# Attention into a routed MoE into a gated product: early work on w3, the token dispatch and both ends of the MoE reordered

**Profile.** How to read it: one execution, slowest core, us unless ns; L and a number is a source line. 1 busy time by engine, 2 the same in 40 slices (tenths; PEclk the granted TensorE clock), 3 DMA queues, 4 the chain that set the end, 5 groups by cost and what they waited for, 6 DMA issues and landing times.

```text
span 757.1 us, 14246 instructions
## 1 busy us (share of the span) xinstructions
PE 715.5 (95%) x4536; PEld 608.9 (80%) x4537; DVE 322.5 (43%) x833; ACT 190.5 (25%) x512; POOL 208.0 (27%) x222
## 2 busy tenths in 40 slices
PE   5999999998799999999999879999999999999995
PEld 3666666776678888888888679899899998998994
DVE  4888888892464444445454511211211112112111
ACT  4777777523122000000012032112012122121210
POOL 6333433376345000000027052212222222222221
PEclk9999999999899999999999989999999999999998
DMA  5455433369354100010105220110100200100001
GB/s 169 123 172 201 143 104 124 126 223 346 88 194 147 64 14 28 14 28 14 28 19 189 84 80 34 40 45 1 69 15 1 84 0 14 69 0 29 14 1 42
DMA packets 28742, 60.13 MB, mean 79 GB/s; under 512 B 7841, under 2 KB 7841, under 8 KB 28705
## 3 DMA queue, kind: packets, MB, share of 16 engines
q1 hardware_dynamic: 20448, 35.48, 14.9%
q10 hardware_dynamic: 5344, 14.68, 5.6%
q0 software_dynamic: 2912, 9.48, 3.3%
HBM read 44.12 MB, written 11.57 MB: 74 GB/s over the span
## 4 chain that ended last, share of the span: by engine, by line
PE 84%; DVE 5%; POOL 4%; issue 4%; DMA 1%; ACT 1%; DVEq 0%; SPq 0%; POOLq 0%; ACTq 0%
PE bank4and L1131 5%; PE bank4and L1133 5%; PE bank4and L1132 5%; PE bank0and L1396 5%; PE bank6and L1133 4%; PE bank6and L1131 4%; PE bank0and L1398 4%; PE bank0and L1397 4%; PE bank6and L1132 4%; PE bank2and L1398 4%; PE bank2and L1396 4%; PE bank2and L1397 4%; PE bank0and L1131 4%; PE bank0and L1133 4%; PE bank0and L1132 4%
## 5 line engine op out<-in xcount | busy, mean ns | idle before, releaser
L539 POOL TENSOR_TENSOR wall<-stage,wall 128x2048 fp32r<-128x2048 f32 (+1 forms) x10 | 46.0, 4599 | 210.5 <-ACT wall L721 155.1
L1108 DVE TENSOR_TENSOR ab_sb<-a_sb,bank2and 128x384 f32<-128x384 f32 x48 | 26.6, 554 | 175.2 <-PE bank2and L1398 175.2
L562 POOL TENSOR_TENSOR abT_lo<-ab_sb,abT_hi 128x384 fp32r<-128x384 f32 x48 | 48.6, 1013 | 143.9 <-ACT abT_hi L746 143.9
L618 ACT ACTIVATE prob<-neg_s,neg_max 128x256 f32<-128x256 f32 (+2 forms) x160 | 74.9, 469 | 32.2 <-DVE neg_max L834 32.0
L742 ACT ACTIVATE a_sb<-bank0and 128x384 f32<-128x384 f32 x48 | 23.6, 492 | 175.1 <-PE bank0and L1398 175.1
L1396 PE MATMUL bank0and<-yT_hi,wall 128*128 128x384 f32 x192 | 64.9, 338 | 1.5 <-DVE yT_lo L1099 1.5
L1397 PE MATMUL bank0and<-yT_lo,wall 128*128 128x384 f32 x192 | 64.7, 337 | 0.0
L1398 PE MATMUL bank0and<-yT_hi,wall 128*128 128x384 f32 x192 | 64.7, 337 | 0.0
L1398 PE MATMUL bank2and<-yT_hi,wall 128*128 128x384 f32 x192 | 64.1, 334 | 0.0
L1396 PE MATMUL bank2and<-yT_hi,wall 128*128 128x384 f32 x192 | 64.1, 334 | 0.0
L1397 PE MATMUL bank2and<-yT_lo,wall 128*128 128x384 f32 x192 | 64.1, 334 | 0.0
(11 more groups left out here) (221 smaller groups left out, 1448.7 us busy)
## 6 DMA issues: line engine op xcount, KB each, us to landing
stage<-in_moe_w ACTq DMA_DIRECT2D x12, 1024.0 KB, 5.2
x_cur<-x_sorted SPq DMA_DIRECT2D x28, 256.0 KB, 2.7
qT<-in_q SPq DMA_DIRECT2D x16, 320.0 KB, 3.0
kT<-in_k SPq DMA_DIRECT2D x16, 320.0 KB, 3.5
v_sb<-in_v SPq DMA_DIRECT2D x16, 320.0 KB, 4.7
row_landed<-in_moe_w SPq DMA_DIRECT2D x8, 512.0 KB, 4.1
y_cur<-y_sb SPq DMA_DIRECT2D x5, 768.0 KB, 3.6
wout_sb<-in_moe_w_out SPq DMA_DIRECT2D x4, 512.0 KB, 4.8
```

Of the source, the lines that this page charges most:

```text
L539: return pool.tensor_tensor(wall[:, ds(lo_at, CH)], stage[j % 2], wall[:, ds(hi_at, CH)].bitcast(F32), ALU.subtract)
L562: pool.tensor_tensor(abT_lo[:, f, :], ab_sb[f % 2], abT_hi[:, f, :].bitcast(F32), ALU.subtract).then_inc(ab_lo_done, 1)
L618: act.activation(prob[u][0:rows, 0:nk], neg_s[u % 5][0:rows, 0:nk], ACT.Exp, scale=-1.0, bias=neg_max[0:rows, u:u + 1], accum_out=rowsum[j ...
L1108: dve.tensor_tensor(ab_sb[f % 2], a_sb[f % 2], bank[2 + f % 2][:, 0:BN], ALU.mult).then_inc(ab_ready, 1)
```

**Old kernel.**

- median of 3 runs: 759.64 us (759.35 to 760.64)
- profiled execution: 759.0 us, span 757.1 us
- PE: 715.5 us (95%)
- PEld: 608.9 us (80%)
- DVE: 322.5 us (43%)
- ACT: 190.5 us (25%)
- POOL: 208.0 us (27%)
- chain that ended last: PE 84%, DVE 5%, POOL 4%, issue 4%

**Computes.**

```python
# attention: 128 positions back, with a linear bias per head
scores = scale * np.matmul(q, k.transpose(0, 1, 3, 2))
mask = (rel >= 0) & (rel < window)
scores = np.where(mask, scores + bias[None], -1000000000.0)
attn = np.exp(scores - np.max(scores, axis=-1, keepdims=True))
attn = attn / (np.sum(attn, axis=-1, keepdims=True) + 1e-09)
x = np.matmul(attn, v)                      # then (tokens, heads * head size)
# MoE: every token goes to the expert of its largest logit
logits = x @ w_gate + modality_bias[modality_id]
e_idx = np.argmax(logits, axis=1)
gate_w = softmax(logits)[np.arange(N), e_idx]
for e in range(E):
    mask = e_idx == e
    h = np.maximum(x[mask] @ w1[e], 0.0)
    out[mask] = gate_w[mask, None] * (h @ w2[e])
# gated product
a = x @ w1
b = x @ w2
out = ((a * b) @ w3) @ w_out
```

**Patch.** Five rows of w3, not three, are loaded and split by GpSimd in pairs 1 to 5, a whole row in each pair, and w_out is loaded beside them. Row buffers are placed so that each row has its own. GpSimd and VectorE no longer split a row between the logits and the first scatter; VectorE splits the last three rows behind the expert table, and the first expert's low parts wait for the last scatter to be issued. The load of that expert's second half waits for the first sorted tile. At the start GpSimd makes the position table and the first pair's bias ahead of the other set-up, ScalarE issues the first two loads of k and runs one exponential early, and VectorE's wait for the cleared buffers stands at the end of the first pair. TensorE does three of the last row's eight products later, and the transposes of the third y tile stand ahead of the empty steps.

```diff
-    EARLY = 3
+    EARLY = 5
...
-    row_bufs = [R_EVEN + n * CH * 4 for n in (6, 7, 5, 2, 3)] + [o.at]
+    after_attention = [R_EVEN + n * CH * 4 for n in (2, 3)] + [o.at]
...
+    row_bufs = [R_EVEN + 6 * CH * 4, a2.at, R_EVEN + 7 * CH * 4, o.at, R_EVEN + 5 * CH * 4] + after_attention
...
 # SyncE
-            load_qk(0, 0)
+            load_q(0, 0)
             load_v(0, 0)
-            load_qk(1, 1)
+            load_q(1, 1)
             load_v(1, 1)
...
                 load_late(p - 1)
-            for n in range(WOUT_LOADS):
-                p = EARLY + 1 + n
-                next_v(p, p % 2)
-                next_qk(p + 2, p % 2)
-                load_wout(n)
+                load_wout(p - 2)
...
             sp.wait_ge(pv_done, PAIRS * PVS)
-            load_late(EARLY)
-            load_late(EARLY + 1)
+            for g in range(EARLY, FC - 1):
+                load_late(g)
             sp.wait_ge(pair_bias_ready, PAIRS + 2)
             load_late(FC - 1)
...
 # GpSimd
+            pool.iota(rel, [[1, 2 * P]], base=-P, channel_multiplier=-1,
+                      allow_small_or_imprecise_dtypes=True).then_inc(rel_ready, 1)
             pool.memset(ident, 0.0).then_inc(ident_zeroed, 1)
...
+            mask_future(0)
+            mask_future(1)
+            mask_far(0, pair_bias[0][:, 0, :], 1)
+            mask_far(1, pair_bias[0][:, 1, :], 2)
+            pool.wait_ge(bias_ready, 4)
+            pool.sem_inc(pair_bias_ready, 1)
             for j in range(2):
                 pool.memset(rowsum[j], 1.0).then_inc(pads_set, 1)
...
+            clear_buffers()
+            for pair in range(1, HP):
...
-            for p in range(1, 2 * EARLY + 1):
+            for p in range(1, EARLY + 1):
                 feed_pair(p // 2, p % 2)
-                split_row_half((p - 1) // 2, (p - 1) % 2)
+                for n in range(2):
+                    split_row_half(p - 1, n)
                 keep_rows(p // 2, p % 2)
...
-            feed_pair(PAIRS // 2 - 1, 1)
-            low_row(EARLY)
-            keep_rows(PAIRS // 2 - 1, 1)
+            for j in range(2):
+                feed_pair(PAIRS // 2 - 1, j)
+                keep_rows(PAIRS // 2 - 1, j)
...
                             x_sb[0:rows, i, b, :], None).then_inc(scattered, 16)
+            pool.sem_inc(rows_sent, 1)
...
 # ScalarE
-            act.wait_ge(ident_ready, 1)
+            for j in range(2):
+                act.dma_start(kT[j], k[j]).then_inc(qk_ld[j], 16)
+            act.wait_ge(rel_ready, 1)
+            act.activation(den[:, 0:1], rel[:, 0:1], ACT.Exp)
...
             high_row(EARLY)
-            high_row(EARLY + 1)
...
+            high_row(EARLY + 1)
             late_rows_out(0)
             high_row(FC - 1)
-            high_row(EARLY + 2)
             late_rows_out(1)
-            high_row(EARLY + 3)
+            late_rows_out(2)
...
             late_rows_out(FC - 3)
+            late_rows_out(FC - 2)
+            act.wait_ge(x_ld[0], 16)
             for j in range(2):
                 act.wait_ge(lo_done, j + 1)
                 load_chunk(expert_chunk(expert_of(0), j + 2), j, stage_ld)
-            late_rows_out(FC - 2)
...
 # VectorE
                 biased_scores(p, j, 4, is_first)
-                if not is_first:
+                if is_first:
+                    dve.wait_ge(cleared, 1)
+                else:
                     keep_logits(p - 1, 1 - j)
...
-            dve.wait_ge(cleared, 1)
             all_pairs(dve, pair)
...
-            low_row(EARLY + 1)
...
-            low_row(EARLY + 2)
-            low_row(EARLY + 3)
+            for g in range(EARLY, FC):
+                low_row(g)
...
-            low_row(FC - 1)
             dve.wait_ge(pair_bias_ready, PAIRS + 2)
+            dve.wait_ge(rows_sent, 1)
             first_expert_low(range(2))
...
 # TensorE
-            late_times_wout(FC - 1, range(0, 6))
+            late_times_wout(FC - 1, range(0, 5))
             transpose_sx(0, 0, 0)
-            late_times_wout(FC - 1, range(6, FC))
+            late_times_wout(FC - 1, range(5, FC - 1))
...
             def step(s, j, half):
+                if isinstance(s, int) and s == 0:
+                    late_times_wout(FC - 1, range(FC - 1, FC))
                 transpose_h(s)
...
             with pe.Else():
+                pe.wait_ge(sx_ready, LIKELY + 2)
+                pe.wait_ge(y_added, E + 2)
+                transpose_y_tile(2, y_sb, bank[4])
                 no_steps(ROUNDS - LIKELY)
...
-            pe.wait_ge(y_added, ROUNDS)
-            transpose_y_tile(2, y_sb, bank[4])
             pe.wait_ge(final_lo_done, 4)
```

More of the change, by code:

```diff
@@ L128, in attention_moe_kernel @@
     late_out = [o(f"late_out{j}", [P, DM]) for j in range(2)]
-    row_bufs = [R_EVEN + n * CH * 4 for n in (6, 7, 5, 2, 3)] + [o.at]
+    after_attention = [R_EVEN + n * CH * 4 for n in (2, 3)] + [o.at]
     neg_s = [o(f"neg_s{j}", [P, 2 * P]) for j in range(5)]
     bias = o("bias", [P, H * 2 * P])
-    assert o.at >= row_bufs[-1] + 2 * F * 4
+    assert o.at >= after_attention[-1] + 2 * F * 4
     rel = o("rel", [P, 2 * P])
@@ L141, in attention_moe_kernel @@
     iota_e = o("iota_e", [P, E + 1])
-    assert o.at <= R_STAGE
+    row_bufs = [R_EVEN + 6 * CH * 4, a2.at, R_EVEN + 7 * CH * 4, o.at, R_EVEN + 5 * CH * 4] + after_attention
+    assert o.at + 2 * F * 4 <= R_STAGE
     row_hi, row_lo, row_landed = [], [], []
@@ L148, in attention_moe_kernel @@
         row_landed.append(Region(at + F * 4)(f"row_landed{j}", [P, F]))
-    row_buf = (0, 1, 2, 3, 4, 0, 1, 5)
     wall = Region(R_EVEN)("wall", [P, 4 * 2 * WE], F32R)
@@ L156, in attention_moe_kernel @@
     y_cur = Region(R_STAGE)("y_cur", [P, BN * KC])
-    r = Region(R_STEP)
+    r = Region(row_bufs[1] + 2 * F * 4)
     lgp = r("lgp", [P, PAIRS, QT, E])
@@ L232, in attention_moe_kernel @@
             sem, ("chain", "centred", "exp_ready", "onehot_ready", "ranks_psum"))
+        rows_sent = sem("rows_sent")
         slots_ready, experts_ready, tables_ready, scattered, meta_ld, gates_ready, y_cleared = map(
@@ L310, in load_pair, with load_q @@
                 sp.dma_start(dst, src[ds(p, 1), :, :].rearrange("o p c -> p (o c)")).then_inc(landed, 16)
+            def load_q(p, j):
+                load_pair(qT[j], q, p, qk_ld[j])
             def load_qk(p, j):
-                load_pair(qT[j], q, p, qk_ld[j])
+                load_q(p, j)
                 load_pair(kT[j], k, p, qk_ld[j])
@@ L323, in load_late @@
             def load_late(g):
-                sp.dma_start(row_landed[row_buf[g]], m_w3[g]).then_inc(late_ld[g], 16)
-            load_qk(0, 0)
+                sp.dma_start(row_landed[g], m_w3[g]).then_inc(late_ld[g], 16)
+            load_q(0, 0)
             load_v(0, 0)
-            load_qk(1, 1)
+            load_q(1, 1)
             load_v(1, 1)
@@ L357, in _ @@
                 load_late(p - 1)
-            for n in range(WOUT_LOADS):
-                p = EARLY + 1 + n
-                next_v(p, p % 2)
-                next_qk(p + 2, p % 2)
-                load_wout(n)
-            with sp.Fori((EARLY + 1 + WOUT_LOADS) // 2, PAIRS // 2 - 1) as it:
+                load_wout(p - 2)
+            with sp.Fori((EARLY + 1) // 2, PAIRS // 2 - 1) as it:
                 for j in range(2):
@@ L377, in store_late @@
                 sp.dma_start(w34_rows[:, g, :], late_out[g % 2]).then_inc(late_st[g % 2], 16)
[L379 to L383, removed]
+            for g in range(FC - 2):
                 store_late(g)
@@ L421, in _, with table, mask_future, mask_far @@
                                pattern=[[-1, P]], channel_multiplier=1).then_inc(ident_ready, 1)
-            pool.iota(rel, [[1, 2 * P]], base=-P, channel_multiplier=-1,
-                      allow_small_or_imprecise_dtypes=True).then_inc(rel_ready, 1)
+            def table(h):
+                return bias[:, h * 2 * P:(h + 1) * 2 * P]
+            def mask_future(h):
+                pool.wait_ge(bias_scaled, h + 1)
+                pool.affine_select(out=table(h), in_=table(h), compare_op=ALU.is_ge, fill=MASKED / scale, base=P,
+                                   pattern=[[-1, 2 * P]], channel_multiplier=1).then_inc(bias_ready, 1)
+            def mask_far(h, dst, step):
+                pool.wait_ge(bias_ready, step)
+                pool.affine_select(out=dst, in_=table(h), compare_op=ALU.is_ge, fill=MASKED / scale, base=WINDOW - 1 - P,
+                                   pattern=[[1, 2 * P]], channel_multiplier=-1).then_inc(bias_ready, 1)
+            mask_future(0)
[4 more added lines that the diff above has]
+            pool.sem_inc(pair_bias_ready, 1)
             for j in range(2):
@@ L429, in _ @@
                 pool.memset(prob[UNITS - 2 + h][:, P + TAIL:2 * P], 0.0).then_inc(pads_set, 1)
[L431 to L439, removed]
             def stage_bias(heads, j):
@@ L456, in clear_buffers @@
                 pool.sem_inc(xo_free, 2)
[L458 to L461, removed]
+            clear_buffers()
```

(35 more changed lines are left out.)

**Forecast.** TensorE was taken as busy nearly throughout, so only its idle stretches could be won: 3 (start) + 5.5 (dispatch) + 2 (end of MoE) - 1 (attention) = 9.5 us, giving 750 us, range 745 to 754.5.

**Outcome.** The edit saved 0.63% of the run time.

The changed kernel took 755.25 us (median of 4 runs, 753.85 to 756.23), the kernel before 759.87 us; the ratio is 0.9937, with a 95% interval of 0.9918 to 0.9956. The forecast was 750 us, so about half of the gain that it counted came.

What follows compares the result with a forecast made beforehand.

Steps and rivals of the forecast that it cites:

- 3 us at the start: First pair: VectorE's wait for cleared buffers and ScalarE's late table load go, about 1.7 plus 1.3 us won.
- 5.5 us in the dispatch: Token sorting: rows 4 to 5 us earlier, TensorE's 1.3 us PSUM wait gone, kept-behind product fills the activation wait.
- 2 us at the end of the MoE: Third y tile's transposes no longer behind TensorE's 3.4 us issue wait; ScalarE and VectorE must follow, so 2 us.
- 1 us for attention: Loss of 1 us in attention: five rows rather than three split, a whole row per pair, weights loaded sooner.
- held up less: Dispatch: first scatter took 1.85 us beside a 1.22 us VectorE split; that split and the low parts move elsewhere.
- about 2.2 us go: Chain to the sorted rows: GpSimd's 2.40 us subtraction beside VectorE's 2.55 us product moves into attention, saving about 2.2 us.
- The way to a slower kernel: Attention: GpSimd's doubled splits hold VectorE some 2.2 us in five pairs, rows still late: about 761 us; slower chance 0.04.

**Why the forecast of 9.5 us came out at 4.6 us.**

**The main cause of what was measured.** The gain came from one wait that the prediction did not price: ScalarE now loads the second half of the first expert, two loads of 1,024 KB, only when the first sorted tile (the first 128 rows in the order of the experts) has landed. In the kernel before these loads were issued from 179.4 us on, while the last scattered rows were still on their way, and those rows took 4.58 us behind the last issue to land. With the wait they take 1.75 us. Without it, and with all else changed, they took 5.66 us, TensorE waited 7.6 us for the first sorted tile rather than 3.2 us, and the ratio went from 0.9937 to 0.9993 (0.9977 to 1.0008): nothing was left of the gain. With this wait alone added to the kernel before, the ratio was 0.9961 (0.9947 to 0.9976). In the profiles, the stretch from the last logits to the second MoE step took 75.25 us before, 71.37 us with the wait alone, 75.58 us with all but the wait and 70.49 us with everything. All other parts of the change together make no difference that these runs resolve. The Trainium skill, "DMA: Bandwidth & Descriptors", section "Queues, rings and completion order", says that each DMA engine takes turns between the queues that have work for it; the landing of 1.75 us with the loads held and 5.66 us with them beside the scatter agrees.

**The sum.** The prediction added 3 us at the start, 5.5 us in the dispatch (the sorting of the tokens) and 2 us at the end of the MoE, and took off 1 us for attention: 9.5 us. By what the paragraphs below find, 0.7 + 4.8 + 0.4 - 0.7, an estimate is 5.2 us, of which the first and the last term are not resolved; measured were 4.6 us.

**The dispatch: nearly the right size, by luck.** The prediction counted 5.5 us; from the last logits to the second step's transposes the profile shows 4.8 us (75.25 to 70.49 us). It expected the sorted rows sooner because the scatter to DRAM would start 2.2 us sooner, once a subtraction of GpSimd no longer ran beside a product of VectorE, and be held up less. The first sorted tile did come 4.45 us sooner behind the last logits (50.24 to 45.79 us): 0.3 us from the start of the scatter, 1.4 us from its issue (30.33 to 28.93 us), 2.8 us from the landing, which the prediction does not mention. The failed step is "about 2.2 us go". GpSimd's subtraction did leave and VectorE's product did fall from 2.55 to 0.32 us, but the next step also needs TensorE's rank products, and these stand in TensorE's order behind nine chunks of the product of w3 and w_out, in both kernels. VectorE came sooner to a result that came no sooner, and waited 1.81 us for it: the ranks started 7.54 us behind the last logits before, and 7.61 us after. With the ranks ahead of three of these chunks the scatter started 1.9 us sooner and the kernel took 751.97 us, ratio 0.9891 (0.987 to 0.9912).

**The scatter was freed by 1.4 us only.** The prediction had the splits of VectorE moved to where they hold up less of it. In the changed kernel's trace three splits in a row began at 161.55 us and the first expert's low parts at 172.02 and 177.02 us, and the scatters beside them took 1.96, 2.47 and 2.08 us where most take 0.97 us. The wait that was to keep the low parts behind the last scatter was passed by 172.02 us, though the last issue ended at 183.74 us: the count that GpSimd raises behind its 20 scatters in program order had come before they were all issued. A version in which that wait holds was not run.

**The start: 3 us counted, 0.7 us found.** The prediction counted 1.7 us of VectorE's wait for buffers that GpSimd clears, and the 1.3 us in which ScalarE loads its table for the exponential. Both waits did go. But of VectorE's 2.72 us only 1.5 us lay behind the first scores, which ended at 5.57 us; with k landing 0.39 us later, VectorE won 0.87 us. With the 1.3 us of the table load ScalarE won 2.17 us, and the first pair's last scores came 1.5 us sooner. After that the products of the first two pairs run at two speeds: 0.63 us for 256 columns at first, 0.38 us later. The changed kernel's profile has these rows of pair 1 on TensorE:

```profile
17.73 0.63 PE L1159 MATMUL bank0and<-kT,qT 64*128 64x256 f32 x1
...
20.30 0.63 PE L1159 MATMUL bank0and<-kT,qT 64*128 64x256 f32 x1
```

and the kernel before these, at the same place of pair 1:

```profile
19.01 0.38 PE L1151 MATMUL bank0and<-kT,qT 64*128 64x256 f32 x1
...
20.57 0.38 PE L1151 MATMUL bank0and<-kT,qT 64*128 64x256 f32 x1
```

In this pair of profiles the earlier start thus runs more of its work at the slow speed, and that it gives back part of the 1.5 us is argued from it, not shown: with either start the fast products begin anywhere from about 17 or 18.5 us to behind 20 us. In four profiles with the new start the first logits came at 21.89, 22.80, 23.38 and 24.64 us (mean 23.2), in three with the old at 23.56, 23.71 and 24.26 us (mean 23.8). With the old start put back the ratio was 0.9946 (0.9928 to 0.9964) against 0.9937 (0.9918 to 0.9956), a difference that is not resolved. The failed step is to count idle time of VectorE and ScalarE in the first pair as time of the kernel: 3 us counted were 2.17 us at ScalarE, 1.5 us at the end of the pair's scores and 0.7 us at the first logits, where the two starts' profiles overlap.

**The end of the MoE: 2 us counted, 0.4 us found.** The prediction took a 3.4 us wait of TensorE ahead of the third tile of y, in which it waits for nothing that the profile shows (an issue wait), for one behind the empty steps, which the change moves. It is now 3.0 us, ahead of the same transposes. With these put ahead of the branch they ran at once, and a wait of 4.27 us stood behind them instead. So it belongs to TensorE's way past the branch around those steps, which the change did not touch; the first product of the final blocks came 0.9 us sooner. The profile of the changed kernel has packets of the instruction queues there (DMA queues between 433 and 434 us, then between 436 and 437 us: packets, MB, share of 16 engines):

```profile
q8 instruction: 1, 0.02, 9.0%
...
q8 instruction: 1, 0.02, 7.4%
```

The Trainium skill, "Runtime: NRT & Kernel Launch", section "Instruction fetch mechanics", says that a taken branch to code that is not at hand stalls until that code has been fetched. The first packet, at the start of the wait that ends at 436.33 us, agrees; the second lies behind the wait. Whose engine's code they carry no row here tells.

**The loss in attention agrees.** One microsecond was counted for five rows of w3 split within attention instead of three. From the first to the last logits six profiles with five rows took 118.9 us on average (118.18 to 119.99), two with three rows 118.25 us: 0.7 us, less than the spread. The way to a slower kernel that the prediction named, GpSimd's doubled splits holding VectorE by 2.2 us in each of five pairs, did not come. Its price of 761 us does not add up either: it takes 11 us off the whole gain of 9.5 us, though with the rows late the 5.5 us of the dispatch would be missing too, which makes about 767 us.

**What to carry to other kernels.**

When a chain ends in many small stores that must land before a load, look at what else is put on the DMA queues in that landing: holding back two large loads whose data nobody needed yet made the gain here, and without that the rest of the change made none that the runs resolve. Before counting a shortened producer as a gain, find the next consumer's other operand: VectorE's 2.2 us became a 1.81 us wait because another engine's queue held its partner. And look whether an issue wait next to a branch belongs to the branch: here moving work from one side of it to the other moved the wait along, and won 0.9 us.

**What was not expected of the hardware.**

- Kernels with the same start begin their fast products at different times. They were seen at 16.88 us in one profile of the new start, and slow still at 20.30 us in another; the first logits differ by 2.75 us between the two. The granted clock reads 1.00 in all of the first 25 us of the changed kernel's profile, though its 0.63 and 0.38 us have nearly the ratio of 512-column products at a granted 0.50 and 1.00 elsewhere (0.63 and 0.39 us, before, between 193 and 199 us). So for that profile it is inferred from durations that this is TensorE's clock at its two levels, 1.2 and 2.4 GHz. With ten products ahead of the first scores the fast ones came at 7.93 us, and there the row and the durations go together: four 256-column products from 10.88 us took 0.68 us on average as the granted clock fell to 0.50, and 0.38 us from 17.92 us, when it was back at 1.00.
- A count raised by GpSimd behind 20 indirect DMAs in program order had let VectorE pass by 172.02 us, 11.7 us before the last of their issues ended (183.74 us).
